# A fused softmax-attention and two-layer MoE kernel on one core: order of the norms, the last scores, the softmax, the fold and the x work

## The edit

The first three loads of k are issued by ScalarE, and the ones for the warm-up matmuls are set first. The squares of q are summed and turned into inverse norms ahead of those of k. Of the last three loads of scores, the upper row half is finished before the lower; softmax, transposition and first quarter of the fold run by row half. The eight warm-up matmuls (`WARM_SOFTMAX`) between scores and softmax go. The last quarter's fold is cut in two, its low part in group 1. Two of the splits of x, the reading of fold quarter 2 and one low part of the weights come later; in the steps where GpSimd works, VectorE seeds the next product ahead of its `aside` work instead of behind it.

```diff
-WARM_START = 4
-WARM_SOFTMAX = 8
+WARM_START = 5
+K_BY_ACT = 3
 WARM_SPLIT = 2
...
 
-X0_HI = (0, 3, 5, 1, 2, 4, 6)
...
-    SUMS_AT = len(loads) - 2
-    assert order[-1] not in split_loads
...
         turned = [bank_a[:, 0:C], bank_c[:, 0:C]]
+        square_sums = [sums[:, 1, 0:KC], bank_e[:, 2 * P:2 * P + KC]]
...
             for c, (t, n) in enumerate(loads):
                 sp.dma_start(qk[c][:, 0], q_tiles[:, t:t + n, :]).then_inc(qk_loaded[c], 16)
-                sp.dma_start(qk[c][:, 1], k_tiles[:, t:t + n, :]).then_inc(qk_loaded[c], 16)
+                if c >= K_BY_ACT:
...
             load_w_in1(0)
+            load_w_in1(1)
             load_v(0)
-            load_w_in1(1)
...
+            nc.gpsimd.memset(ones[:, :], 1.0).then_inc(ones_ready, 1)
...
-            nc.gpsimd.memset(ones[:, :], 1.0).then_inc(consts_ready, 1)
...
             w_in1_low(0)
             pool.wait_ge(diag_ready, KC)
+            w_in1_low(1)
             x0_low(0)
-            pool.wait_ge(x_combined, 1)
-            w_in1_low(1)
             x0_low(1)
-            pool.wait_ge(x_combined, 4)
-            pool.wait_ge(x0_lo_by_dve, 1)
             w_in1_low(2)
+            pool.wait_ge(x0_lo_by_dve, len(X0_LO_DVE))
             w_in1_low(3)
...
                 pool.wait_ge(w_out1_loaded, 16)
-                pool.wait_ge(fold_made, KC * (f // QUARTERS + 1))
+                if f // QUARTERS > 0:
+                    pool.wait_ge(fold_made, KC * (f // QUARTERS))
+                else:
+                    for m in range(KC):
...
-                if g == 1:
-                    pool.wait_ge(wi_lo_ready, 6)
-                    pool.wait_ge(x0_lo_by_dve, len(X0_LO_DVE))
...
             combine_w1(1)
             split_wo1(0)
             split_wo1(1)
-            wi1_low(2)
             split_wo1(2)
             split_wo1(3)
+            wi1_low(2)
             combine_w1(2)
-            wi1_low(3)
             split_wo1(4)
             split_wo1(5)
+            wi1_low(3)
...
             combine_w2(0)
-            combine_w2(1)
             for u in range(GROUPS):
                 for at_ in (2 * u, 2 * u + 1):
                     split_wo2(at_)
+                if u + 1 < GROUPS:
+                    combine_w2(u + 1)
                 wi_low(wu[u % 2], GROUPS + u, GROUPS - 2 + u + 1)
-                if u + 2 < GROUPS:
-                    combine_w2(u + 2)
...
-            pe.wait_ge(consts_ready, 4)
+            pe.wait_ge(ones_ready, 1)
             keep_warm(WARM_START)
-
...
+                for m in range(KC):
+                    for n in range(2):
+                        row = norm_sq[:, x, n, :]
+                        part = row[:, m * P:(m + 1) * P] if x == 0 else half_of(row, m)
+                        mm = nc.tensor.matmul(square_sums[x][:, m:m + 1], part, ones[:, 0:1],
+                                              start=(n == 0), stop=(n == 1))
+                mm.then_inc(k_summed if x else q_summed, 1)
...
-            for at_, c in enumerate(order[:-1]):
-                if at_ == SUMS_AT:
-                    sum_squares()
+            def turn_att(m):
+                pe.wait_ge(exps_ready, m + 1)
+                for j in range(KC):
+                    mm = nc.tensor.transpose(turned[m][:, j * P:(j + 1) * P], att[:, m, j * P:(j + 1) * P], ident[:, :])
+                mm.then_inc(att_turned, 1)
+
+            def score_half(c, m):
+                pe.wait_ge(qk_loaded[c], 32)
+                for j in range(loads[c][1]):
+                    if m == KC - 1 and c == LAST_LOADS[-1] and j == loads[c][1] - 1:
+                        turn_att(0)
+                    mm = nc.tensor.matmul(scores[:, m, 0:C], half_of(qk[c][:, 1, j, :], m), qk[c][:, 0, j, :],
+                                          start=False, stop=(c == LAST_LOADS[-1] and j == loads[c][1] - 1))
+                return mm
+
+            for c in order[:-3]:
                 t, n = loads[c]
                 if c in split_loads:
                     s = split_loads.index(c)
...
                 mm.then_inc(scored, 1)
+            score_half(LAST_LOADS[0], 0)
+            score_half(LAST_LOADS[1], 0)
+            sum_squares(0)
+            sum_squares(1)
+            score_half(LAST_LOADS[2], 0).then_inc(first_half_scored, 1)
             spread_inverse()
-            c = order[-1]
-            pe.wait_ge(qk_loaded[c], 32)
-            for m in range(KC):
-                for j in range(loads[c][1]):
-                    mm = nc.tensor.matmul(scores[:, m, 0:C], half_of(qk[c][:, 1, j, :], m), qk[c][:, 0, j, :],
-                                          start=False, stop=(j == loads[c][1] - 1))
-                mm.then_inc(scored if m == KC - 1 else first_half_scored, 1)
-            keep_warm(WARM_SOFTMAX)
-
-            for m in range(KC):
-                pe.wait_ge(exps_ready, m + 1)
+            for c in LAST_LOADS:
+                score_half(c, 1).then_inc(scored, 1)
+            keep_warm(WARM_SPLIT)
+
+            def fold_with(g, m, att_T, w, first, last):
                 for j in range(KC):
-                    mm = nc.tensor.transpose(turned[m][:, j * P:(j + 1) * P], att[:, m, j * P:(j + 1) * P], ident[:, :])
-                mm.then_inc(att_turned, 1)
-            keep_warm(WARM_SPLIT)
+                    mm = nc.tensor.matmul(fold_bank[g][m], att_T[:, j, m * P:(m + 1) * P], w[:, g, j, :],
+                                          start=(first and j == 0), stop=(last and j == KC - 1))
+                return mm
+
+            def fold_high(g, m):
+                pe.wait_ge(w_in1_hi_ready, g + 1)
+                fold_with(g, m, att_T_hi, w_in1_hi, True, False)
+                fold_with(g, m, att_T_lo, w_in1_hi, False, False)
+
+            def fold_low(g, m):
+                pe.wait_ge(w_in1_lo_ready, g + 1)
+                fold_with(g, m, att_T_hi, w_in1_lo, False, True).then_inc(fold_made, 1)
...
+                fold_high(g, m)
+                fold_low(g, m)
+
+            def fold_first(m):
+                pe.wait_ge(att_T_hi_ready, m + 1)
+                pe.wait_ge(w_in1_lo_ready, 1)
+                fold_with(0, m, att_T_hi, w_in1_hi, True, False)
+                fold_with(0, m, att_T_hi, w_in1_lo, False, False)
+                pe.wait_ge(att_T_lo_ready, m + 1)
+                fold_with(0, m, att_T_lo, w_in1_hi, False, True).then_inc(fold0_made[m], 1)
+
+            fold_first(0)
+            turn_att(1)
+            fold_high(1, 0)
+            fold_first(1)
+            fold_low(1, 0)
+            fold(1, 1)
+            fold(2, 0)
+            fold(2, 1)
...
                 product(bank_a, A11, B11, G, True).then_inc(p1_made, 1)
-                if G > 0:
+                if G == 1:
+                    fold_low(QUARTERS - 1, 0)
+                    fold_low(QUARTERS - 1, 1)
+                elif G > 1:
                     contract(C11, 0, G - 1)
                     contract(C11, 1, G - 1)
+                if G > 0:
                     pe.wait_ge(p5_ready, G)
                 first_weights(4)
                 inputs(T1)
                 product(bank_e, S1, T1, G, True).then_inc(p5_made, 1)
-                if G == 0:
-                    fold(QUARTERS - 1, 0)
+                if G == 1:
+                    contract(C11, 0, G - 1)
+                    contract(C11, 1, G - 1)
                 inputs(T2)
                 pe.wait_ge(seed_ready, G + 1)
                 product(bank_b, S2, T2, G, False).then_inc(u2_made, 1)
...
                     contract(C21, 0, G - 1)
+                else:
+                    fold_high(QUARTERS - 1, 0)
                 first_weights(6)
                 inputs(T3)
                 pe.wait_ge(u4_seeded, G + 1)
...
                     contract(C21, 1, G - 1)
                 else:
-                    fold(QUARTERS - 1, 1)
+                    fold_high(QUARTERS - 1, 1)
...
-            act.wait_ge(consts_ready, 4)
+            for c, (t, n) in enumerate(loads[:K_BY_ACT]):
+                act.dma_start(qk[c][:, 1], k_tiles[:, t:t + n, :]).then_inc(qk_loaded[c], 16)
+            act.wait_ge(ones_ready, 1)
+            act.wait_ge(consts_ready, 3)
...
             split_w_in1(0)
-            split_x(0, X0_HI[0])
-            act.wait_ge(norm_step, 1)
-            nc.scalar.activation(norm[:, :], norm[:, :], ACT.Sqrt).then_inc(root_ready, 1)
+            split_w_in1(1)
+            act.wait_ge(q_norm_step, 1)
+            nc.scalar.activation(roots[0], norm[:, 0, :], ACT.Sqrt).then_inc(root_ready, 1)
+            act.wait_ge(k_norm_step, 1)
+            nc.scalar.activation(roots[1], norm[:, 1, :], ACT.Sqrt).then_inc(root_ready, 1)
             nc.scalar.activation(early_exp[:, :], ones[:, 0:1], ACT.Exp)
-            split_x(0, X0_HI[1])
-            act.wait_ge(inv_spread, 1)
-            nc.scalar.activation(inv_row[:, :], sums[:, 0, 0:C], ACT.Copy).then_inc(inv_row_ready, 1)
-            split_w_in1(1)
-            split_x(0, X0_HI[2])
-
-            for m in range(KC):
+
```

(168 more changed lines are left out.)

42 lines of the change are left out of this document (19 added, 23 removed).

## What the kernel has to compute

```python
# q, k, v: (1, 6016, 256) f32; w_in: (256, 2048), w_out: (2048, 256), for each of the two layers
def _attn_ref(q, k, v, tau):
    qn = q / (np.linalg.norm(q, axis=1, keepdims=True) + 1e-06)
    kn = k / (np.linalg.norm(k, axis=1, keepdims=True) + 1e-06)
    s = kn.transpose(0, 2, 1) @ qn / tau          # 256 x 256
    s = s - s.max(-1, keepdims=True)
    a = np.exp(s)
    a /= a.sum(-1, keepdims=True) + 1e-09
    return v @ a                                  # (6016, 256)

def _moe_ref(x, w_in, w_out):
    h = x @ w_in
    return (h * np.clip(h + 3.0, 0.0, 6.0) / 6.0) @ w_out

def _moe2_ref(x, w_in, w_out):
    h = np.maximum(x @ w_in, 0.0)
    return (h * h) @ w_out

def reference(**kwargs):
    x = _attn_ref(**attn_kwargs).reshape(6016, 256)
    return _moe2_ref(_moe_ref(x, **moe_kwargs), **moe2_kwargs)
```

## Baseline

| what | value |
|---|---|
| median of 3 runs | 1038.38 us (1037.38 to 1039.3) |
| the profiled execution's own time | 1037.87 us |
| its span in the profile | 1036.1 us |
| PE busy | 1026.4 us (99%) |
| DVE busy | 784.3 us (76%) |
| ACT busy | 668.6 us (65%) |
| POOL busy | 148.9 us (14%) |
| granted TensorE clock | 0.999 |
| chain that ended last | PE 96%, DVE 2%, ACT 1%, issue 1% |

### One profiled run, no edit

One profiled execution on the slowest core, in us unless ns is written; L12 is line 12 of the kernel. 1 busy time (PEld: TensorE's weight loads), 2 busy tenths in 40 slices (PEclk: granted clock), 3 DMA queues, 4 the chain that ended last, 5 costly groups with the idle time before them and its releaser, 6 DMA issues.

```text
span 1036.1 us, 13634 instructions
## 1 busy us (share of the span) xinstructions
PE 1026.4 (99%) x4640; PEld 862.8 (83%) x4640; DVE 784.3 (76%) x1203; ACT 668.6 (65%) x1125; POOL 148.9 (14%) x173
## 2 busy tenths in 40 slices
PE   9999999999999999999999999999999999999997
PEld 8978788888888888888998878888888888888997
DVE  6888977877877877777877787777787787787765
ACT  7877666666766666666667666665665665565654
POOL 4579400000000000100166720000000000000000
PEclk9999999999999999999999999999999999999999
DMA  9821101000101101111012201011003003100101
GB/s 338 265 78 41 42 21 45 17 11 31 41 1 41 36 1 41 31 41 41 1 41 83 87 1 42 1 43 40 1 1 81 1 1 77 41 1 1 41 1 36
DMA packets 71718, 46.24 MB, mean 45 GB/s; under 512 B 51424, under 2 KB 60896, under 8 KB 71648
## 3 DMA queue, kind: packets, MB, share of 16 engines
q1 hardware_dynamic: 69792, 44.91, 14.6%
q10 hardware_dynamic: 1856, 0.46, 0.2%
HBM read 33.03 MB, written 12.32 MB: 44 GB/s over the span
## 4 chain that ended last, share of the span: by engine, by line
PE 96%; DVE 2%; ACT 1%; issue 1%; DMA 0%; POOL 0%; SPq 0%; DVEq 0%; ACTq 0%; POOLq 0%
PE acc L589 16%; PE acc L593 16%; PE acc L590 16%; PE bank_bc L566 8%; PE bank_bc L568 8%; PE bank_bc L567 8%; PE bank_a L567 4%; PE bank_a L568 4%; PE bank_a L566 4%; PE acc L521 4%; PE bank_e L568 2%; PE bank_e L566 2%; PE bank_e L567 2%; DVE gated_lo L1040 1%; DVE xr L899 0%
## 5 line engine op out<-in xcount | busy, mean ns | idle before, releaser
L1040 DVE TENSOR_TENSOR gated_lo<-gated,gated_hi 128x512 fp32r<-128x512 f32 (+1 forms) x384 | 270.5, 706 | 115.3 <-ACT gated_hi L798 114.8
L593 PE MATMUL acc<-gated_lo,wo_hi 128*128 128x512 f32 (+1 forms) x768 | 295.9, 385 | 0.6 <-DVE gated_lo L1040 0.6
L589 PE MATMUL acc<-gated_hi,wo_lo 128*128 128x512 f32 (+1 forms) x768 | 296.0, 385 | 0.0
L590 PE MATMUL acc<-gated_hi,wo_hi 128*128 128x512 f32 (+1 forms) x768 | 295.8, 385 | 0.0
L798 ACT ACTIVATE gated_hi<-gated 128x512 fp32r<-128x512 f32 (+1 forms) x384 | 236.1, 616 | 31.0 <-PE acc L593 26.9
L593 PEld LDWEIGHTS acc<-gated_lo,wo_hi 128*128 128x128 f32 x768 | 144.2, 188 | 28.4 <-DVE gated_lo L1040 1.4
L589 PEld LDWEIGHTS acc<-gated_hi,wo_lo 128*128 128x128 f32 x768 | 144.2, 188 | 27.3 <-ACT gated_hi L798 0.2
L590 PEld LDWEIGHTS acc<-gated_hi,wo_hi 128*128 128x128 f32 x768 | 144.2, 188 | 26.7
L566 PE MATMUL bank_bc<-xs_hi,wi_hi 128*128 128x512 f32 (+1 forms) x384 | 149.4, 389 | 1.8 <-DVE bank_bc L1052 1.2
L567 PE MATMUL bank_bc<-xs_lo,wi_hi 128*128 128x512 f32 (+1 forms) x384 | 148.0, 385 | 0.0
L568 PE MATMUL bank_bc<-xs_hi,wi_lo 128*128 128x512 f32 (+1 forms) x384 | 148.0, 385 | 0.0
(11 more groups left out here) (129 smaller groups left out, 1346.6 us busy)
## 6 DMA issues: line engine op xcount, KB each, us to landing
qk<-q_dram SPq DMA_DIRECT2D x23, 256.0 KB, 7.5
qk<-k_dram SPq DMA_DIRECT2D x23, 256.0 KB, 8.1
v_raw<-v_dram SPq DMA_DIRECT2D x40, 128.0 KB, 3.1
y_dram<-y_sb SPq DMA_DIRECT2D x10, 512.0 KB, 2.6
xr<-y_dram SPq DMA_DIRECT2D x10, 512.0 KB, 4.9
out_dram<-out_sb SPq DMA_DIRECT2D x40, 128.0 KB, 2.8
w_in_raw<-w_in_dram SPq DMA_DIRECT2D x4, 512.0 KB, 5.8
w_out_raw<-w_out_dram SPq DMA_DIRECT2D x1, 2048.0 KB, 8.2
```

What stands on the lines that cost most here:

```text
L589: nc.tensor.matmul(to, wo_lo[:, f, cols], gated_hi[:, tile, 0:n], start=(upper and g == 0), stop=False)
L590: nc.tensor.matmul(to, wo_hi[:, f, cols], gated_hi[:, tile, 0:n], start=False, stop=False)
L593: mm = nc.tensor.matmul(to, wo_hi[:, f, cols], gated_lo[:, tile, 0:n], start=False, stop=(not upper and g == GROUPS - 1))
L1040: nc.vector.tensor_tensor(gated_lo[:, tile, 0:n], gated[:, tile, 0:n], gated_hi[:, tile, 0:n].bitcast(F32), ALU.subtract) \
```

## Timing with the edit

The kernel became slower, by 0.7%.

A forecast was written before the change was run, and what follows sets the result against it. It took TensorE to bound the kernel, with only gaps between matmuls to win. Terms 0.4 + 0.3 + 1.4 + 0.2 = 2.3 us, taken from 1038.4 us, gave 1036.1 us, between 1034.3 and 1038.4.

The forecast's parts named there:

- the first 122 us: Whole kernel: the change can only win the gaps between matmuls, and nearly all of these lie in this opening stretch.
- Steps 5 and 6 give 0.2 us: Groups 40 to 55: a gain of 0.2 us, the last term of the sum.
- The prediction's way to the other side: Groups 1 to 3: GpSimd's weights come late, about 3 us of stalls eat all gains, 1039.2 us; no own chance given.
- The rest of the sum, 2.1 us: Terms besides steps 5 and 6: start 0.4 us, stretch up to group 2 0.3 us, groups 2 to 5 1.4 us.
- The start, 0.4 us: Scoring's wait for the first k loads: issuing them from a second engine brings them in about 0.4 us sooner.
- The fold's first matmul 1.8 us sooner: Scores to fold: upper half's softmax runs under lower half's scores, replacing a 1.95 us wait; some 1.8 us sooner, mostly given back.
- The whole stretch up to group 2 at 0.3 us saved: Scores to group 2: earlier fold, mostly given back as group 1's first output weights come 1 to 2 us late; 0.3 us.
- 1.4 us of it back: Groups 2 to 5: of 2.0 us lost where VectorE does x work, seeding first wins back 1.4 us.

The follow-up runs named there:

- the best kernel but one: The change with GpSimd's old second-layer order, first two output weights split before the x-split wait, and low parts moved earlier for the v load: 1035.40 us, ratio 0.9981.

## Looking back

### Why the prediction was wrong

The kernel was expected to take 1036.1 us, faster by 2.3 us; it took 1046.2 us, slower by 7.4 us. The main step that failed was the one on steps 5 and 6 (groups 40 to 55 of 96, in which GpSimd prepares the second layer's weights): the prediction put them at a gain of 0.2 us, and in the trace they lose 5.4 us from group 42 to group 60. With it went the premise that what the change could move lay nearly all in the first 122 us.

**Main cause.** GpSimd's combining of the second layer's input weights was moved from one unit ahead to behind the output weights of the unit before (a unit is the share of a layer's weights that one group of a step needs). The diff has this move; neither the description of the change nor the prediction speaks of it. With this alone changed in the kernel before, the time went to 1045.80 us, ratio 1.0083 [1.0069, 1.0097]; with this alone undone in the change, from 1046.20 to 1038.39 us, ratio 1.0000 [0.9991, 1.0009]. It closes a ring: the output weights' transfer is issued only after GpSimd's low parts of the last unit and, at the worst, landed 6.6 us after them; GpSimd splits them, then combines; ScalarE, which takes its work in order, has its split of the combined weights in front of the group's ramps and waited 13.4 us for GpSimd in four units, 5.8 us in the last but one. GpSimd's round took up to 13.64 us where a group takes 10.20 us. TensorE waited 2.45 us once, and groups 50, 51 and 52 took 10.59, 11.19 and 14.84 us. With the output weights' transfer issued first and GpSimd's new order left in, the kernel took 1039.36 us: it is order and transfer together that cost.

**"Steps 5 and 6 give 0.2 us".** This is the failed step. It looked only at VectorE's new order there and put GpSimd's at nothing, without a reason. The kernel before hid the danger: GpSimd is busy for 14% of the span. Its share of busy time says nothing of a loop in which it waits for transfers: 19.6 us of such waits, six of them, for the input weights, stood in steps 5 and 6 of the kernel before. They were free since GpSimd was one unit ahead of ScalarE; the change spent that lead. The prediction's way to the other side named late weights of GpSimd too, but in groups 1 to 3, at 3 us, and not here.

**The rest of the sum, 2.1 us.** It failed too. With the ring undone the kernel took the time of the kernel before (ratio 1.0000 [0.9991, 1.0009]), so start, softmax, fold and VectorE's order together gave nothing within 0.9 us. Term by term:

**The start, 0.4 us.** Not seen, and too small for single traces: in eight traces of the same start the norm sums began between 40.62 and 42.19 us. With all loads of k issued by SyncE again the best kernel but one took 1036.03 instead of 1035.40 us, with ratios of 0.9982 and 0.9981 and intervals of 0.0009 to each side.

**The fold's first matmul 1.8 us sooner.** Right: from the norm sums to the fold 6.59 us instead of 8.49 us, 1.90 us less. Group 1 did start 2.18 us sooner.

**"The whole stretch up to group 2 at 0.3 us saved".** Right in mechanism, wrong in size. The first output weights came late, as expected; the wait was 2.63 us where 1 to 2 us were allowed. In the kernel before these weights were ready at 67.47 us, 0.24 us ahead of their use; now they were ready 2.4 us later, at 69.85 us, and TensorE came to group 1 2.18 us sooner. What was missing is the clock: behind the wait the granted clock was 0.50 for the six contraction matmuls, 1.2 us more. Group 2 started 1.19 us late instead of 0.7 us early with the start's term. With the first two output weights split while GpSimd stood idle for VectorE, group 1 shrank from 15.43 to 11.80 us, and the kernel from a ratio of 1.0000 to 0.9992.

The Trainium skill, "TensorE: Matmul & The Clock Gate", section "What's actually happening", says that a gate passes part of the clock's pulses by how busy TensorE was before. By that rule the two granted levels here are its two states, and the trace agrees: 0.50 behind the wait of 2.63 us, 1.00 elsewhere in the same group. Which waits it follows can't be told from their length here: in the change with VectorE's old order in every step, a wait of 2.65 us left the clock at 1.00.

**Groups 2 to 5, "1.4 us of it back".** Wrong. They lost 0.9 us more. VectorE's new order (seeding the next product ahead of its x work), put alone into the kernel before, gained 0.36 us from group 2 to 8. The x work of VectorE is only one part of these waits. Another is the load of v, which may start only when GpSimd has read the weights in its place. The change moved that GpSimd work back, so the load began at 89.06 instead of 81.80 us and held VectorE for 2.04 us in the middle of its work. With this work of GpSimd and ScalarE put forward again, on top of the early output weights, the load began at 82.50 us and the time went from 1036.96 to 1035.40 us, ratios 0.9992 and 0.9981.

With the second-layer order put back, the output weights and the v load early, and VectorE's new order kept out of step 5, the kernel took 1034.52 us, ratio 0.9969 [0.9958, 0.9981] to the kernel before. So the gain was there to be had, but not in the change as it was made, nor with the one reordered loop put back.

What stays open: what makes the matmuls of groups 44 to 46 follow each other at 0.207 instead of 0.203 us in most of these kernels, 0.7 us in all. No wait stands behind it, and VectorE's order doesn't decide it: the kernel before with GpSimd's new order alone has VectorE's old order and shows it, the change with the last low part made early has the new order and does not. Why the clock fell behind some waits and not behind others is open as well.

### What to carry to other kernels

Before work is moved in an engine's queue, follow every result of it to its reader and ask what else stands in that reader's queue: an engine that is 14% busy sets the pace once an in-order engine waits for it in front of critical work. A loop through a transfer has to be summed as a loop (issue, landing, work, the wait that allows the next issue) and held against the time of one iteration of the engine that bounds the kernel; the lead of one unit is what makes it free. Where a neighbour must stand idle for a shared resource, fill the stretch with what that engine needs first, in short pieces.

### What the runs showed of the hardware

Two VectorE subtractions of 128x512 with both inputs in SBUF took 1.28 us with GpSimd idle and 3.46 us with one GpSimd subtraction of 2.45 us beside them: VectorE was stopped for about as long as GpSimd's instruction took. The Trainium skill, "SBUF — State Buffer", section "SBUF: two separate sides", calls the port pair that the two share "an **exclusive lock**, not a bandwidth split"; the trace agrees, with 2.18 us lost beside an instruction of 2.45 us.

A wait of TensorE can cost more than its length, and its length does not tell whether it will. Behind the waits of 2.63 and 2.45 us in the kernel after, the granted clock was 0.50 for about 3 us, and in group 1 six matmuls of 128x512 followed each other at 0.43 us instead of 0.23 us, 1.2 us more. In the kernel before with GpSimd's new order a wait of only 2.05 us had the half clock behind it. In the change with VectorE's old order a wait of 2.65 us had not, and with the last low part made early waits of 2.26 and 2.24 us had not: the clock stayed at 1.00 there.
